# Who copies the transposed probabilities out of PSUM: half a tile on each of two engines, or whole tiles in turn

**Profile.** One profiled execution on the slowest core, in us unless ns is written; L12 is line 12 of the kernel. 1 busy time (PEld: TensorE's weight loads), 2 busy tenths in 40 slices (PEclk: granted clock), 3 DMA queues, 4 the chain that ended last, 5 costly groups with the idle time before them and its releaser, 6 DMA issues.

```text
span 485.3 us, 8775 instructions
## 1 busy us (share of the span) xinstructions
PE 458.8 (95%) x2988; PEld 353.1 (73%) x2989; DVE 337.0 (69%) x702; ACT 263.6 (54%) x553; POOL 40.3 (8%) x53
## 2 busy tenths in 40 slices
PE   5989999999999999999999679999999999999994
PEld 2566676676676776767676339898989898989893
DVE  4587777777777777787786547676767686858541
ACT  3476666566566576566565406464646463737330
POOL 7000000000000000000130230010101101010101
PEclk9999999999999999999999889999999999999998
DMA  7787377656875699537444144839392929384300
GB/s 137 174 169 164 65 155 229 145 135 187 186 218 119 155 317 232 180 62 157 160 155 150 56 173 164 287 136 319 107 348 85 358 87 337 113 318 128 121 1 29
DMA packets 58796, 82.74 MB, mean 170 GB/s; under 512 B 29399, under 2 KB 32527, under 8 KB 58768
## 3 DMA queue, kind: packets, MB, share of 16 engines
q1 hardware_dynamic: 54672, 75.67, 54.6%
q0 software_dynamic: 2240, 6.31, 3.4%
q10 hardware_dynamic: 1856, 0.40, 0.4%
HBM read 47.24 MB, written 16.81 MB: 132 GB/s over the span
## 4 chain that ended last, share of the span: by engine, by line
PE 85%; DVE 5%; DMA 3%; ACT 2%; issue 2%; SPq 1%; POOL 1%; ACTq 0%; POOLq 0%; DVEq 0%
PE score_ps L1077 19%; PE score_ps L1092 18%; PE pv_ps L953 14%; PE score_ps L925 13%; PE pT_ps L938 13%; PE prep_ps L884 2%; PE prep_ps L874 2%; ACT probs L473 2%; PE prep_ps L970 1%; PE pT_ps L1062 1%; PE prep_ps L971 1%; DVE one_negmax L649 1%; SPq L301 1%; DMA proj_in<-in_proj 1%; DMA slots<-dispatch 1%
## 5 line engine op out<-in xcount | busy, mean ns | idle before, releaser
L649 DVE TENSOR_REDUCE one_negmax<-score_ps 128x1 f32<-128x768 f32 x96 | 91.4, 952 | 21.6 <-PE score_ps L925 21.2
L473 ACT ACTIVATE probs<-score_ps,exp_coef 128x768 f32<-128x768 f32 x96 | 95.4, 994 | 8.9 <-DVE exp_coef L652 8.4
L485 ACT ACTIVATE probsT<-pT_ps 128x384 f32<-128x384 f32 x96 | 47.3, 493 | 82.4 <-PE pT_ps L938 82.2
L938 PEld LDWEIGHTS pT_ps<-ident,probs 128*128 128x128 f32 x576 | 64.5, 140 | 33.4 <-issue 24.4
L938 PE MATMUL pT_ps<-ident,probs 128*128 128x128 f32 x576 | 81.2, 277 | 3.4 <-DVE probsT L662 3.1
L953 PE MATMUL pv_ps<-probsT,v_in 128*64 128x384 f32 x384 | 72.5, 499 | 0.7 <-ACT xT_half L493 0.7
L662 DVE COPY probsT<-pT_ps 128x384 f32<-128x384 f32 x96 | 53.2, 554 | 26.3 <-PE pT_ps L938 26.2
L925 PE MATMUL score_ps<-hi_mask 128*128 128x384 f32 x192 | 57.8, 382 | 2.7 <-ACT probs L473 1.8
L566 ACT ACTIVATE w_hi<-w_raw 128x512 fp32r<-128x512 f32 x64 | 40.0, 625 | 35.1 <-PE score_ps L1092 35.1
L1092 PE MATMUL score_ps<-w_hi,h_hi 128*128 128x512 f32 x128 | 51.0, 399 | 0.0
L1092 PE MATMUL score_ps<-w_hi,h_lo 128*128 128x512 f32 x128 | 50.5, 394 | 0.0
(11 more groups left out here) (125 smaller groups left out, 593.8 us busy)
## 6 DMA issues: line engine op xcount, KB each, us to landing
w_raw<-in_moe_w SPq DMA_DIRECT2D x16, 2048.0 KB, 8.4
lo_hi<-split SPq DMA_DIRECT2D x30, 384.0 KB, 5.8
dispatch<-zero_row SPq DMA_DIRECT2D x6, 1028.0 KB, 6.0
hi_mask<-split SPq DMA_DIRECT2D x15, 384.0 KB, 6.8
slots<-dispatch SPq DMA_DIRECT2D x8, 514.0 KB, 3.7
q_in<-in_q SPq DMA_DIRECT2D x32, 96.0 KB, 2.9
v_in<-in_v SPq DMA_DIRECT2D x8, 384.0 KB, 3.3
out_moe<-zero_row SPq DMA_DIRECT2D x6, 512.0 KB, 6.4
```

The costliest lines, as they stand in the source:

```text
L473: act.activation(probs[:, t % NP, :].rearrange("p (a c) -> p a c", a=2), score_ps[t % 2][:, :, 0:HALF], ACT.Exp, bias=exp_coef[:, t, 1:2], ...
L485: act.activation(probsT[:, j // JH, h, JH:J, (j % JH) * P:(j % JH + 1) * P], pT_ps[1][:, 0:HALF].rearrange("p (a c) -> p a c", a=JH), ACT. ...
L649: ve.tensor_reduce(one_negmax[:, t, 1:2], score_ps[t % 2][:, :, 0:HALF], AX.XY, ALU.max, negate=True).then_inc(s.max_done, 1)
L938: last = pe.transpose(pT_ps[bank_n][:, a * P:(a + 1) * P], probs[:, t % NP, kt * P:(kt + 1) * P], ident[:])
```

**Timings so far.**

- measured time: 486.87 us
- the profiled execution: 487.02 us
- its span, first to last instruction: 485.3 us
- TensorE busy: 458.8 us (95%)
- VectorE busy: 337.0 us (69%)
- ScalarE busy: 263.6 us (54%)
- stretch 60 to 255 us (attention): TensorE, VectorE, ScalarE busy: 192.36, 150.53, 121.33 us of 195.00
- chain that ended last: share on TensorE: 85%
- granted TensorE clock in that stretch: 1.00 of full speed

**Task.**

```python
# q, k, v: (2, 8, 768, 64) float32
scores = scale * np.matmul(q, k.transpose(0, 1, 3, 2))
scores = np.where(mask, scores, -1000000000.0)
scores = scores - np.max(scores, axis=-1, keepdims=True)
attn = np.exp(scores)
attn = attn / (np.sum(attn, axis=-1, keepdims=True) + 1e-09)
x = np.matmul(attn, v)
...
logits = x @ w_gate                       # expert = argmax, up to `capacity` tokens each
h = np.maximum(np.einsum('ecd,edf->ecf', disp, w1), 0.0)
y = np.einsum('ecf,efd->ecd', h, w2)
```

**Change tried.** VectorE copies all six blocks of even tiles in one operation, and ScalarE all six of odd tiles, instead of three blocks of every tile each. The two banks become one PSUM tensor, so that one operation can read both. One pair of semaphores (`pT_done`, `pT_copied`) takes the place of two pairs: it is raised once for all six transposes and once for the copy of a tile, and the transposes of a tile wait for the whole copy of the tile before. The product with v waits for the same count.

```diff
-        pT_ps = [bank("pT_ps0"), bank("pT_ps1")]
+        pT_two = ctx.enter_context(nc.psum_tensor("pT_two", [P, 2, 512], fp32))
+        pT_ps = [pT_two[:, 0, :], pT_two[:, 1, :]]
...
# ScalarE
                 if warm or t >= NP:
-                    act.wait_ge(s.pT1, g - NP + 1)
+                    act.wait_ge(s.pT_done, g - NP + 1)
...
-            def pT1_copy(i, t, warm):
+            def pT_copy(i, t, warm):
...
-                act.wait_ge(s.pT1, g + 1)
-                if warm and t % J == 0:
+                act.wait_ge(s.pT_done, g + 1)
+                if warm and t % J == 1:
                     act.wait_ge(s.pv_done, i * 2 + t // J - 1)
-                act.activation(probsT[:, j // JH, h, JH:J, (j % JH) * P:(j % JH + 1) * P],
-                               pT_ps[1][:, 0:HALF].rearrange("p (a c) -> p a c", a=JH),
-                               ACT.Copy).then_inc(s.pT1_copied, 1)
+                act.activation(probsT[:, j // JH, h, :, (j % JH) * P:(j % JH + 1) * P]
+                               .rearrange("p (n a) c -> p n a c", n=2),
+                               pT_two[:, :, 0:HALF].rearrange("p n (a c) -> p n a c", a=JH),
+                               ACT.Copy).then_inc(s.pT_copied, 1)
...
-                    if t >= 2:
-                        pT1_copy(i, t - 2, warm)
-                    elif prev:
-                        pT1_copy(i - 1, TILES - 2 + t, prev_warm)
+                    if t > 2 and t % 2 == 1:
+                        pT_copy(i, t - 2, warm)
+                    elif prev and t == 1:
+                        pT_copy(i - 1, TILES - 1, prev_warm)
...
# VectorE
-                ve.tensor_copy(probsT[:, j // JH, h, 0:JH, (j % JH) * P:(j % JH + 1) * P],
-                               pT_ps[0][:, 0:HALF].rearrange("p (a c) -> p a c", a=JH)).then_inc(s.pT0_copied, 1)
+                ve.tensor_copy(probsT[:, j // JH, h, :, (j % JH) * P:(j % JH + 1) * P]
+                               .rearrange("p (n a) c -> p n a c", n=2),
+                               pT_two[:, :, 0:HALF].rearrange("p n (a c) -> p n a c", a=JH)).then_inc(s.pT_copied, 1)
...
-                    if t >= 2:
-                        pT0_copy(i, t - 2, warm)
-                    elif prev:
-                        pT0_copy(i - 1, TILES - 2 + t, prev_warm)
+                    if t >= 2 and t % 2 == 0:
+                        pT_copy(i, t - 2, warm)
+                    elif prev and t == 0:
+                        pT_copy(i - 1, TILES - 2, prev_warm)
...
# TensorE
                 pe.wait_ge(s.exp_done, g + 1)
-                for bank_n, (done, copied) in enumerate(((s.pT0, s.pT0_copied), (s.pT1, s.pT1_copied))):
-                    if warm or t >= 1:
-                        pe.wait_ge(copied, g)
-                    for a in range(JH):
-                        kt = bank_n * JH + a
-                        last = pe.transpose(pT_ps[bank_n][:, a * P:(a + 1) * P],
-                                            probs[:, t % NP, kt * P:(kt + 1) * P], ident[:])
-                    last.then_inc(done, 1)
+                if warm or t >= 1:
+                    pe.wait_ge(s.pT_copied, g)
+                for kt in range(J):
+                    last = pe.transpose(pT_ps[kt // JH][:, kt % JH * P:(kt % JH + 1) * P],
+                                        probs[:, t % NP, kt * P:(kt + 1) * P], ident[:])
+                last.then_inc(s.pT_done, 1)
```

More of the change, by code:

```diff
@@ L191, in build_program @@
             masks_h1 scores_ready max_done bias_ready
-            exp_done pT0 pT1 pT0_copied pT1_copied pv_done xT_ready tail_ps logits_read tail_read sums_ready
+            exp_done pT_done pT_copied pv_done xT_ready tail_ps logits_read tail_read sums_ready
             exps_in exps_done onehot_ready pos_ready rows_ready totals_ready x_scattered w1_loaded w2_loaded
@@ L536, in _ @@
             pair(PAIRS - 1, 1, nxt=False)
-            pT1_copy(PAIRS - 1, TILES - 2, True)
-            pT1_copy(PAIRS - 1, TILES - 1, True)
+            pT_copy(PAIRS - 1, TILES - 1, True)
             xT_copy(PAIRS - 1, 0)
@@ L653, in maximum, with pT_copy @@
                                         one_negmax[:, t, :], ALU.is_lt, ALU.mult).then_inc(s.bias_ready, 1)
-            def pT0_copy(i, t, warm):
+            def pT_copy(i, t, warm):
                 g = i * TILES + t
                 j, h = t // 2, t % 2
-                ve.wait_ge(s.pT0, g + 1)
+                ve.wait_ge(s.pT_done, g + 1)
                 if warm and t % J == 0:
                     ve.wait_ge(s.pv_done, i * 2 + t // J - 1)
-                ve.tensor_copy(probsT[:, j // JH, h, 0:JH, (j % JH) * P:(j % JH + 1) * P],
-                               pT_ps[0][:, 0:HALF].rearrange("p (a c) -> p a c", a=JH)).then_inc(s.pT0_copied, 1)
+                ve.tensor_copy(probsT[:, j // JH, h, :, (j % JH) * P:(j % JH + 1) * P]
+                               .rearrange("p (n a) c -> p n a c", n=2),
+                               pT_two[:, :, 0:HALF].rearrange("p n (a c) -> p n a c", a=JH)).then_inc(s.pT_copied, 1)
             def sums(i, par):
@@ L786, in _ @@
             pair(PAIRS - 1, 1, nxt=False, route=route_rows)
-            pT0_copy(PAIRS - 1, TILES - 2, True)
-            pT0_copy(PAIRS - 1, TILES - 1, True)
+            pT_copy(PAIRS - 1, TILES - 2, True)
             sums(PAIRS - 1, 1)
@@ L932, in transpose_probs @@
                 pe.wait_ge(s.exp_done, g + 1)
-                for bank_n, (done, copied) in enumerate(((s.pT0, s.pT0_copied), (s.pT1, s.pT1_copied))):
-                    if warm or t >= 1:
-                        pe.wait_ge(copied, g)
-                    for a in range(JH):
-                        kt = bank_n * JH + a
-                        last = pe.transpose(pT_ps[bank_n][:, a * P:(a + 1) * P],
-                                            probs[:, t % NP, kt * P:(kt + 1) * P], ident[:])
-                    last.then_inc(done, 1)
+                if warm or t >= 1:
[4 more added lines that the diff above has]
+                last.then_inc(s.pT_done, 1)
             def values(i, half, kt, par, warm):
                 if kt == 0:
-                    pe.wait_ge(s.pT0_copied, i * TILES + (half + 1) * J)
+                    pe.wait_ge(s.pT_copied, i * TILES + (half + 1) * J)
                     if half == 0:
@@ L949, in values @@
                         pe.wait_ge(s.xT_ready, i * 2 + half)
-                if kt == JH:
-                    pe.wait_ge(s.pT1_copied, i * TILES + (half + 1) * J)
                 for h in range(2):
@@ L1046, in _ @@
                 if kt == J - 1:
-                    pe.wait_ge(s.pT0_copied, PAIRS * TILES)
+                    pe.wait_ge(s.pT_copied, PAIRS * TILES)
                     positions(2 * B - 2)
```

**After the run.** The kernel now needs 3.9% more time.

The kernel became slower: 506.28 us (median of 4 runs, 505.83 to 507.92) against 486.93 us, a ratio of 1.0387 with a 95% interval of 1.0352 to 1.0422. The span of the profiled execution grew from 485.3 to 503.8 us, by 18.5 us.

The account below looks back on a forecast made before the run. TensorE was taken to bound the kernel, busy 192.36 of 195.00 us where the change acts. Waits of 14 us plus 1 to 3 us, with only 2.6 us of idle to absorb them, gave 502 us, range 496 to 508.

Parts of the forecast that it names:

- Fewer copies save nothing: VectorE and ScalarE: halving the number of copies relieves two engines that are not the limit, and takes their overlap away.
- The copies of even tiles hide behind scores and a product with v: Odd steps: scores and a product with v lie between two tiles' transposes, so VectorE's whole-tile copy is hidden.
- 0.43 us in steps 0, 6, 8 and 10, 14 us in all: TensorE waits 0.80 + 0.14 - 0.51 = 0.43 us for ScalarE's copy, four steps in 8 passes: 14 us.
- 1 to 3 us for the high parts of the next pass and the last two tiles: Later high parts for the next pass, and the last two tiles with nothing between them, add 1 to 3 us.
- The first term: TensorE's waits for ScalarE's copy in steps 0, 6, 8 and 10: 32 x 0.43 = 14 us.
- the second: The 1 to 3 us added for the next pass's later high parts and the last two tiles.
- The way to the other side: TensorE's waits are slack later steps take back, and saved copies remove the stretch's remaining waits: 485 us; faster by over 0.3%: 0.03.

**Why the prediction came out as it did.**

The main cause of the measured slowdown, 506.28 us against 486.93: with the change the two PSUM banks of the transposes come free together and late, after all six transposes and a whole copy, and in even steps TensorE has little more than one tile's scores to fill that time. Relative to the transposes, ScalarE's copy began as before and ended 0.32 us later. In steps 8 and 10 of a pass of 12 TensorE waited for it, and the next transposes started 1.86 us after the ones before instead of 1.42 (7.4 us of the loss). In steps 0, 2 and 6 the exponential behind the copy in ScalarE's queue came later by as much, and the next scores waited for it (6.8 us); in step 4 TensorE hung on both the copy and what stands behind it (1.8 us). It takes both halves of the change. With whole tiles copied in turn but bank by bank the kernel took 488.94 us, and with halves on both engines but one hand-over per tile 491.11 us, beside 487.83 us for the kernel before on that chip. With the engines exchanged it took 506.32 us, so it is the place of the copy in the order of work that costs, not the engine that makes it.

Step t of a pass is TensorE's scores of tile t, the transposes of tile t - 2 and what stands beside them; odd steps also hold 8 to 12 matmuls of a product with v. By point:

- **Fewer copies save nothing.** Right. The copies shrank by 8.3 us on ScalarE (47.3 to 39.0 us) and by 7.3 us on VectorE, and no step became shorter for it, apart from fractions of a microsecond in the first pass. Most steps were paced by TensorE's own work, and in those that were paced by ScalarE's queue the copy that lies there became longer, not shorter.
- **The copies of even tiles hide behind scores and a product with v.** Right for the steady passes: the six odd steps of the fourth pass took 18.40 us before and 18.41 us after. With only VectorE's half of the change (490.53 us), a steady pass grew by at most 0.06 us. The prediction gave this part no cost, and it has some outside the steady passes: VectorE's copy grew by 0.40 us, and there four steps in the first and the last two passes grew by as much, 1.7 us from the first to the last scores.
- **0.43 us in steps 0, 6, 8 and 10, 14 us in all.** The mechanism was right and the size nearly. ScalarE's copy of 768 columns, estimated at 0.80 us from shorter ones, took 0.812 us, and TensorE started 0.14 us after its end, as assumed. Steps 8 and 10 lost 0.49 us each, of which 0.44 us is the later start of the transposes. Steps 0 and 6 lost 0.32 us, since there the scores of the next step hung on the exponential already, and only the lengthening of the copy in front of it (812 - 493 = 319 ns) comes through. The four steps together lost 2.27 + 2.24 + 3.71 + 3.70 = 11.9 us.
- **1 to 3 us for the high parts of the next pass and the last two tiles.** This is the term that was mis-sized. Steps 2 and 4 alone lost 2.29 + 1.83 = 4.1 us, and the end after the last scores 1.9 us, 6.0 us together. In steps 2 and 4 three more transposes, for the next pass, lie between two tiles' transposes, and so the latter start only 0.13 and 0.21 us later than before (1.87 and 1.95 us after the ones before, instead of 1.74). But ScalarE's queue runs copy, high part (the rounded copy of the next pass's q or k), exponential without a gap. In step 2 the exponential came 0.32 us later, and the next scores started 0.14 us after it, as they had before. In step 4 the later transposes cost 0.21 us, and the hash matmuls of the next pass another 0.13 us, since they hang on VectorE's low part, which is made from the high part. Step 2, like steps 0 and 6, was bound by ScalarE's queue already, in a kernel whose TensorE was 95% busy. At the end, the waits between the last tiles cost 1.3 us, and after them TensorE's granted clock was 0.50 for a stretch, where it was 1.00 before, which cost 1.6 us more; 1.0 of these 2.9 us was made up before the experts, in a stretch that was longest in the trace of the kernel before.
- **The total.** 502 us was forecast, with a range of 496 to 508 us; 506.28 us were measured. By span the rise of 18.5 us is 8.6 us in steps 0, 2, 4 and 6, 7.4 us in steps 8 and 10, 0.6 us in odd steps and 1.9 us behind the last scores. The first term was 2.1 us too high and the second 3.0 to 5.0 us too low, so it is partly luck that the total lies as near as it does.
- **The way to the other side,** that later steps take the waits back, didn't occur: in each of the third to the sixth pass the loss was 2.3 us, and their odd steps stayed as they were.

The Trainium skill, "VectorE: DVE Perf Modes", section "The TRN2 errata — SBUF-src ops pay a fixed extra latency per instruction", gives a copy from PSUM to SBUF a fixed part and, without a faster mode, one cycle per column, at 1.2 GHz on ScalarE and 0.96 GHz on VectorE. By it 384 more columns are an estimated 320 ns on ScalarE and 400 ns on VectorE. The traces agree: 812 - 493 = 319 ns and 956 - 554 = 402 ns. The Trainium skill, "PSUM — Partial Sum Buffer", section "Summary: rules for kernel authors", advises to guard PSUM by bank when one is read while matmuls run into another. The runs put a price on that here: with whole tiles copied in turn the kernel took 488.94 us guarded by bank, in two operations per tile, and 506.28 us guarded as one pair of banks, in one.

**What to carry to other kernels.**

Two banks are a double buffer only as long as each has its own hand-over; before merging two small copies into one, lay out the time from the first write to the next first write, with the copy serial behind all the writes, and compare it with the other work that the limiting engine has in exactly that gap. Do this for each step of the loop, because one short gap per two tiles cost 3.9% here while the other hid its longer copy. And follow every consumer in the copying engine's queue, not only the one that waits for the copy: 6.8 of the 16.65 us lost between the first and the last scores came through an exponential that merely stood behind it.

**What the runs showed of the hardware.**

Splitting a copy is cheap when its halves stand back to back: two copies of 384 columns took 0.88 us on ScalarE and 1.02 us on VectorE, one of 768 took 0.81 and 0.96 us. Merging thus saved 0.06 to 0.07 us of an engine's time per tile, while starting the first half after three transposes instead of six gained 0.32 us.

The waits behind the last scores cost more than their own time. After TensorE had stood idle for 0.99 and 1.14 us ahead of the last two tiles' transposes, its granted clock was 0.50 (the 1.2 GHz level) between 283 and 286 us, and six transposes took 1.51 us instead of 0.84; in the kernel before, with waits of 0.41 us in the same two places, it stayed at 1.00. With the engines exchanged the trace shows the same fall, and in the other three experiments, with shorter waits or only one longer one, none at this place. That the waits brought it about was not tested by itself.
